# Attention's value matmuls in 16-bit parts

## The edit

The turned probabilities are kept as two fp16 parts: ScalarE copies the bank to a high part, VectorE subtracts that part from the bank and stores the low part. The values are kept as three bf16 parts, which GpSimd makes in four steps in place of one copy. TensorE multiplies the high part with all three and the low part with two, five matmuls per key block, all added up in the same place. TensorE waits for the low part where it waited for the copy. The turned sink probabilities get a float32 tile of their own, which ScalarE copies.

```diff
-        v_one = sf("v_one", [P, 2, 2, BLOCKS, DV])
+        v_one = [sf(f"v_one{q}", [P, 2, 2, BLOCKS, DV], BF16) for q in range(3)]
+        v_rest = sf("v_rest", [P, 2, BLOCKS, D])
...
-        pt = sf("pt", [P, BLOCKS, 4 * P])
+        pt_hi = sf("pt_hi", [P, BLOCKS, 4 * P], FP16)
+        pt_lo = sf("pt_lo", [P, BLOCKS, 4 * P], FP16)
+        sink_t = sf("sink_t", [P, P])
...
-                nc.gpsimd.tensor_copy(v_one[:, i % 2, :, :, 0:D], v_raw[:, i % 2]).then_inc(v_ready, 1)
+                parts = [piece[:, i % 2, :, :, 0:D] for piece in v_one]
+                nc.gpsimd.tensor_copy(parts[0], v_raw[:, i % 2]).then_inc(v_step, 1)
+                pool.wait_ge(v_step, 3 * i + 1)
+                nc.gpsimd.tensor_tensor(v_rest[:], v_raw[:, i % 2], parts[0], ALU.subtract).then_inc(v_step, 1)
+                pool.wait_ge(v_step, 3 * i + 2)
+                nc.gpsimd.tensor_copy(parts[1], v_rest[:]).then_inc(v_step, 1)
+                pool.wait_ge(v_step, 3 * i + 3)
+                nc.gpsimd.tensor_tensor(parts[2], v_rest[:], parts[1], ALU.subtract).then_inc(v_ready, 1)
...
-            def copy_turned(t):
+            def columns(u):
+                return 2 * P if u == 0 else 4 * P
+
+            def high_turned(t):
                 i, u = t // BLOCKS, t % BLOCKS
                 act.wait_ge(turned, t + 1)
-                if i >= 1:
-                    act.wait_ge(pv_done, t - BLOCKS + 1)
-                nc.scalar.copy(pt[:, u, :], pt_bank[t % 2][:]).then_inc(copied_act, 1)
+                if t < UNITS:
+                    if i >= 1:
+                        act.wait_ge(pv_done, t - BLOCKS + 1)
+                    nc.scalar.copy(pt_hi[:, u, 0:columns(u)], pt_bank[t % 2][:, 0:columns(u)]).then_inc(pt_high, 1)
+                if u == 0 and i >= 1:
+                    if i >= 2:
+                        act.wait_ge(pair_summed, i - 1)
+                    nc.scalar.copy(sink_t[:], pt_bank[t % 2][:, 2 * P:3 * P]).then_inc(sink_copied, 1)
...
-            def copy_first(i):
...
-            def copy_third(i):
...
+            def low_turned_probs(t):
+                u = t % BLOCKS
+                w = 2 * P if u == 0 else 4 * P
+                dve.wait_ge(pt_high, t + 1)
+                if t >= BLOCKS:
                     dve.wait_ge(pv_done, t - BLOCKS + 1)
+                if u == 0 and t > 0:
+                    dve.wait_ge(sink_copied, t // BLOCKS)
+                nc.vector.tensor_tensor(pt_lo[:, u, 0:w], pt_bank[t % 2][:, 0:w], pt_hi[:, u, 0:w],
+                                        ALU.subtract).then_inc(pt_low, 1)
...
-                    if u == 2:
-                        copy_first(i)
-                    elif u == 4 and i >= 1:
+                    if 2 <= t < UNITS + 2:
+                        low_turned_probs(t - 2)
+                    if u == 4 and i >= 1:
                         normalize(i - 1)
-                    elif u == 5 and t < UNITS:
-                        copy_third(i)
...
-            def wait_copied(t):
...
+            def wait_split(t):
+                if t < UNITS:
+                    pe.wait_ge(pt_low, t + 1)
...
-                        last = nc.tensor.matmul(dst, pt[:, u, n * P:(n + 1) * P], v_one[:, i % 2, a, kb, :],
-                                                start=u == 0, stop=False, skip_group_check=True)
+                        for step, (p, q) in enumerate(((pt_hi, 0), (pt_hi, 1), (pt_hi, 2), (pt_lo, 0), (pt_lo, 1))):
+                            last = nc.tensor.matmul(dst, p[:, u, n * P:(n + 1) * P], v_one[q][:, i % 2, a, kb, :],
+                                                    start=u == 0 and step == 0, stop=False, skip_group_check=True)
                         n += 1
...
-                pe.wait_ge(copied_dve, len(BY_DVE) * (i + 1) + 1)
+                pe.wait_ge(sink_copied, i + 1)
...
-                    last = nc.tensor.matmul(o_bank[a][:, 2 * DV:BLOCKS * DV], pt[rows, 0, 2 * P:3 * P],
+                    last = nc.tensor.matmul(o_bank[a][:, 2 * DV:BLOCKS * DV], sink_t[rows, :],
```

More of the change, by code:

```diff
@@ L219, in attention_to_experts_program @@
         turned = sem("turned")
-        copied_act = sem("copied_act")
-        copied_dve = sem("copied_dve")
+        pt_high = sem("pt_high")
+        pt_low = sem("pt_low")
+        sink_copied = sem("sink_copied")
+        v_step = sem("v_step")
         sink_packed = sem("sink_packed")
@@ L309, in attention_to_experts_program @@
         CONSTS = 5
-        BY_DVE = (0, 3)
-        BY_ACT = tuple(u for u in range(BLOCKS) if u not in BY_DVE)
         W2_BY_DVE = 2
@@ L494, in _ @@
             nc.gpsimd.memset(mask[:], 0.0)
-            nc.gpsimd.memset(v_one[:], 1.0)
+            nc.gpsimd.memset(v_one[0][:], 1.0)
+            nc.gpsimd.memset(v_one[1][:], 0.0)
+            nc.gpsimd.memset(v_one[2][:], 0.0)
             nc.gpsimd.memset(p_sink[:], 0.0)
@@ L632, in exp @@
                                          bias=s_min[:, i % 2, u, a:a + 1], scale=-1.0).then_inc(exp_done, 1)
-            def copy_turned(t):
+            def columns(u):
+                return 2 * P if u == 0 else 4 * P
+            def high_turned(t):
                 i, u = t // BLOCKS, t % BLOCKS
                 act.wait_ge(turned, t + 1)
-                if i >= 1:
-                    act.wait_ge(pv_done, t - BLOCKS + 1)
-                nc.scalar.copy(pt[:, u, :], pt_bank[t % 2][:]).then_inc(copied_act, 1)
+                if t < UNITS:
[6 more added lines that the diff above has]
+                    nc.scalar.copy(sink_t[:], pt_bank[t % 2][:, 2 * P:3 * P]).then_inc(sink_copied, 1)
             def band_attention():
-                for t in range(UNITS + 1):
+                for t in range(UNITS + 2):
                     if t < UNITS:
                         exp(t)
-                    if t > 0 and (t - 1) % BLOCKS in BY_ACT:
-                        copy_turned(t - 1)
+                    if t > 0:
+                        high_turned(t - 1)
             def all_keys_head(n, b, h):
@@ L774, in mask_min @@
                                                    ).then_inc(masked, 1)
-            def copy_first(i):
[L777 to L780, removed]
-                    dve.wait_ge(pv_done, t - BLOCKS + 1)
-                    dve.wait_ge(pair_summed, i - 1)
-                nc.vector.tensor_copy(pt[:, 0, lo:hi], pt_bank[t % 2][:, lo:hi]).then_inc(copied_dve, 1)
-            def copy_third(i):
[L786 to L790, removed]
+            def low_turned_probs(t):
[3 more added lines that the diff above has]
+                if t >= BLOCKS:
+                    dve.wait_ge(pv_done, t - BLOCKS + 1)
+                if u == 0 and t > 0:
+                    dve.wait_ge(sink_copied, t // BLOCKS)
+                nc.vector.tensor_tensor(pt_lo[:, u, 0:w], pt_bank[t % 2][:, 0:w], pt_hi[:, u, 0:w],
+                                        ALU.subtract).then_inc(pt_low, 1)
             def normalize(i):
@@ L1179, in turn @@
                 if t >= 2:
-                    wait_copied(t - 2)
+                    wait_split(t - 2)
                 if t < UNITS:
@@ L1199, in values @@
                         pe.wait_ge(pair_out, i)
-                wait_copied(t)
+                wait_split(t)
                 n = 0
```

## The computation

```python
scores = scale * np.matmul(q, k.transpose(0, 1, 3, 2))
keep = is_sink | in_window            # 4 sinks, window of 128
scores = np.where(keep, scores, -1000000000.0)
scores = scores - np.max(scores, axis=-1, keepdims=True)
a = np.exp(scores)
a = a / (np.sum(a, axis=-1, keepdims=True) + 1e-09)
return np.matmul(a, v).astype(np.float32)
...
x = _moe_ref(x=x, **moe_kwargs)
return _moe2_ref(x=x, **moe2_kwargs)
```

## Baseline

| | us |
|---|---|
| median of 3 runs | 1171.48 (1170.9 to 1171.53) |
| the profiled execution, its own time | 1169.48 |
| its span | 1167.6 |
| TensorE busy, whole span | 1099.3 (94%) |
| weight loads busy | 912.5 (78%) |
| VectorE busy | 426.1 (36%) |
| ScalarE busy | 386.0 (33%) |
| GpSimd busy | 127.2 (11%) |
| share of the value matmuls' line in the chain that ended last | 7% |

### Profiler output for the unedited kernel

How to read it: one execution, slowest core, us unless ns; L and a number is a source line. 1 busy time by engine, 2 the same in 40 slices (tenths; PEclk the granted TensorE clock), 3 DMA queues, 4 the chain that set the end, 5 groups by cost and what they waited for, 6 DMA issues and landing times.

```text
span 1167.6 us, 17935 instructions
## 1 busy us (share of the span) xinstructions
PE 1099.3 (94%) x6226; PEld 912.5 (78%) x6227; DVE 426.1 (36%) x1054; ACT 386.0 (33%) x754; POOL 127.2 (11%) x155
## 2 busy tenths in 40 slices
PE   6999999945999999999977999999999999999998
PEld 4777777624888998899966887887887887887886
DVE  4545555584122233222336333223323223323222
ACT  3555555513112233211433442222222222222222
POOL 4000000028100012000214231000000100000000
PEclk9999999966999999999998999999999999999999
DMA  7565560537931215111112002001000100000000
GB/s 242 162 204 175 169 207 11 218 106 280 401 114 36 72 36 180 59 49 36 36 62 65 1 20 81 10 1 47 27 1 36 36 0 36 0 0 36 1 1 36
DMA packets 44419, 95.92 MB, mean 82 GB/s; under 512 B 7376, under 2 KB 11472, under 8 KB 43856
## 3 DMA queue, kind: packets, MB, share of 16 engines
q1 hardware_dynamic: 40368, 82.14, 20.9%
q0 software_dynamic: 4000, 13.11, 3.4%
HBM read 54.35 MB, written 40.89 MB: 82 GB/s over the span
## 4 chain that ended last, share of the span: by engine, by line
PE 89%; DVE 3%; DMA 2%; ACT 2%; POOL 1%; issue 1%; POOLq 0%; SPq 0%; DVEq 0%; ACTq 0%
PE banks L1405 21%; PE banks L1391 21%; PE banks L1340 13%; PE banks L1353 12%; PE banks L1205 7%; PE banks L1167 5%; PE banks L1186 5%; DMA w_raw<-in_w 2%; PE banks L1292 1%; PE banks L1328 1%; PE banks L1378 1%; PE banks L1216 1%; DVE g_lo L1134 1%; DVE g L1131 1%; ACT relu L737 1%
## 5 line engine op out<-in xcount | busy, mean ns | idle before, releaser
L1131 DVE SCALAR_TENSOR_TENSOR g<-relu,banks 128x512 f32<-128x512 f32 x96 | 66.1, 688 | 286.1 <-ACT relu L737 286.1
L737 ACT ACTIVATE relu<-banks,three 128x512 f32<-128x512 f32 x96 | 66.1, 689 | 294.2 <-PE banks L1391 294.2
L1405 PE MATMUL banks<-w_out_hi,g_hi 128*128 128x512 f32 x384 | 152.7, 398 | 2.9 <-DVE g_lo L1134 2.9
L1391 PE MATMUL banks<-yt_hi,w_in_hi 128*128 128x512 f32 x384 | 149.5, 389 | 1.5 <-DVE yt_lo L1113 1.5
L1405 PE MATMUL banks<-w_out_lo,g_hi 128*128 128x512 f32 x384 | 149.8, 390 | 0.0
L1405 PE MATMUL banks<-w_out_hi,g_lo 128*128 128x512 f32 x384 | 149.7, 390 | 0.0
L1391 PE MATMUL banks<-yt_hi,w_in_lo 128*128 128x512 f32 x384 | 149.5, 389 | 0.0
L1391 PE MATMUL banks<-yt_lo,w_in_hi 128*128 128x512 f32 x384 | 149.4, 389 | 0.0
L1340 PE MATMUL banks<-xe_hi,w_hi 128*128 128x256 f32 x448 | 128.8, 287 | 6.2 <-DVE xe_lo L1065 4.3
L1340 PE MATMUL banks<-xe_lo,w_hi 128*128 128x256 f32 x448 | 127.7, 285 | 0.0
L1340 PE MATMUL banks<-xe_hi,w_lo 128*128 128x256 f32 x448 | 127.6, 285 | 0.0
(11 more groups left out here) (189 smaller groups left out, 1624.0 us busy)
## 6 DMA issues: line engine op xcount, KB each, us to landing
qk_raw<-in_qk_t SPq DMA_DIRECT2D x16, 778.0 KB, 5.7
w_raw<-in_w SPq DMA_DIRECT2D x24, 512.0 KB, 12.3
x_sorted<-zeros SPq DMA_DIRECT2D x20, 512.0 KB, 7.0
xe<-x_sorted SPq DMA_DIRECT2D x14, 512.0 KB, 4.0
y_sorted<-ye SPq DMA_DIRECT2D x14, 512.0 KB, 3.0
v_raw<-in_v SPq DMA_DIRECT2D x16, 384.0 KB, 8.2
x_plain<-x_all SPq DMA_DIRECT2D x4, 1536.0 KB, 13.0
out_y<-od SPq DMA_DIRECT2D x6, 1024.0 KB, 4.3
```

What stands on the lines that cost most here:

```text
L737: nc.scalar.activation(relu3[:, j % 2, :], bank[j % 2][:], ACT.Relu, bias=three[:]).then_inc(f_relu, 1)
L1131: nc.vector.scalar_tensor_tensor(g6[:, j % 2, :], relu3[:, j % 2, :], 6.0, bank[j % 2][:], ALU.min, ALU.mult).then_inc(g6_ready, 1)
L1391: last = nc.tensor.matmul(bank[j % 2][:], w[:, c, j * P:(j + 1) * P], y[:, p, c, :], start=n == 0, stop=n == 3 * KC - 1)
L1405: last = nc.tensor.matmul(bank[4 + r][:], g[:, j % 2, r * P:(r + 1) * P], w[:, j, :], start=j == 0 and n == 0, stop=j == J2 - 1 and n == 2)
```

## On the chip

The edit cost 0.72% of the run time.

The changed kernel takes 1179.68 us (median of 18 runs, 1167.71 to 1186.82); the kernel before takes 1169.88 us (18 runs, 1167.64 to 1171.7). Two of the 18 runs, 1185.51 and 1186.82 us, count as slow and are left out of the ratio, which is 1.0072 with a 95% interval of 1.0055 to 1.0088 (the other 16 runs have a median of 1178.68 us). The spread has grown too: 4 us before, 16 us after over those 16 runs.

What follows compares the result with a forecast made beforehand. TensorE was taken to bound the attention, with weight loads setting the value matmuls' spacing. From 1171.5 us, minus 20 for those matmuls, plus 5 for the longer chain, gave 1156.5 us; predicted 1157 us, range 1142 to 1185.

Steps and rivals of the forecast that it cites:

- 20 us gained in the value matmuls: Attention's value matmuls: five instructions at about 36 ns, 180 ns per key block, 58 ns less; 20 us over 352 blocks.
- a longer chain through ScalarE and VectorE: Attention: turned block to values through ScalarE then VectorE, normalization behind one more subtraction; 0.3 us per pair, 5 us in all.
- Paid in full, as long as the other engines keep up.: Attention: TensorE, busy all 30.00 us from 90 to 120 us, sets the pace; VectorE and ScalarE stay under it.
- strongest rival: Value matmuls: 16-bit load hidden no better, 59 ns spacing, 297 ns per key block, 21 us more, 1192 us; slower 0.24.

Runs made afterwards that it cites:

- the smaller blank fill: The changed kernel, with the blank fill of the three value parts before the attention writing only the 65th column of each block; 1176.55 us, ratio 1.0057.

## Looking back

### Why the forecast was wrong

The forecast was 1157 us: 20 us gained in the value matmuls, 5 us lost to a longer chain through ScalarE and VectorE. Measured were 1179.68 us in place of 1169.88. That this lies inside the stated range of 1142 to 1185 us is luck, for nothing in the forecast's sum or its rival stands for what cost the time.

**The main cause.** TensorE stood still five times in the attention, 11.2 us in all, where its new, longer stream of instructions met data loads. A key block became ten instructions (five matmuls, five weight loads) within about 150 ns in place of four within 230. Four of the waits, 2.3 to 3.0 us, fell among value matmuls and one of 0.9 us among the turned blocks behind them, each for nothing that the profile shows. With the half clock that followed two of them they make up most of the 18.7 us by which disturbed pairs were longer, and that nearly cancels the attention's gain of 20.4 us. With a start 2.7 us later the attention ended 0.9 us behind the one before, and the layers behind it lost another 7.6 us (below). With the five products made by two wide matmuls, the same columns and the same chain of waits, none of these waits was left, every pair took 10.92 or 10.93 us and the kernel 1151.25 us. With the five matmuls kept and the data loads taken away, the same stream passed the same five places without a break, and twelve pairs took 11.14 us each. So the stream of five narrow matmuls and the data traffic are both needed. That it is the fetch of instructions that comes late beside the data is inferred, from four things: the waits stand at the same five matmuls in two traces, where the smaller blank fill had moved every one of them in time; each ends 1.2 to 1.6 us behind a 16 KB packet of instructions; data then fill the DMA engines (94.3% around the first wait); and the profile names no releaser. Whether it takes the faster draw or only the larger number of packets was not separated.

**"Paid in full, as long as the other engines keep up."** This is the step that failed. Since TensorE sets the pace, the forecast took what the value matmuls save to be paid in full. It asked whether VectorE, ScalarE and GpSimd could follow, and they could: some 1.5 us of waits on them in the whole attention. It never asked whether TensorE could be supplied with instructions, and so put at nothing the five waits, 11.2 us, and what followed from them.

**The size of the gain was right.** The forecast took the spacing to fall to 36 ns per instruction and the pair to save 58 ns per key block. An undisturbed pair is 1.28 us shorter, over 22 key blocks 58 ns each. The composition differs a little: inside a bunch of value matmuls the spacing fell further, to about 30 ns, while a whole bunch of 40 took 1.31 us, 33 ns each. The Trainium skill, "TensorE: Matmul & The Clock Gate", section "Weight-path perf modes — Fast Weight Load (FWL) and DoubleRow", says that a load of 128 weights is sped up by itself when the type isn't fp32; the traces agree, 98 ns per load against 192 in float32. The forecast's strongest rival, a 16-bit load that hides no better and makes the spacing 59 ns, is therefore not what made the kernel slower.

**The 5 us for the longer chain** through ScalarE and VectorE were too many. The waits on these two engines were some 1.5 us in all, and with the wide matmuls, the chain unchanged, no pair varied by more than 0.01 us.

**Nothing behind the attention was in the sum.** There the profiled execution lost 7.6 us on unchanged code. The up matmuls of the experts waited 3.8 us on "issue" in place of 0.5, and the granted clock was 0.91 in place of 1.00 from 300 to 320 us. Padding the kernel before with as many instructions, and changing nothing else, brought such a wait up as well: 7.3 us. So the longer program costs there too, 4.5 us from the experts' first up matmul until their layer is done (349.3 us in place of 344.8). Another 2.7 us are lost in the dense layer, and the padded kernel loses the same there (546.8 us in both, 544.1 before). What sets the size of the wait, from 2.6 to 7.3 us over four kernels, stays open.

**The start was missed too.** Two more blank fills on GpSimd moved the first matmul from 10.03 to 12.71 us. With the fills cut to the column of ones it started at 8.98 us; in the median (1176.55 us) this couldn't be told from the scatter.

### What to carry to other kernels

Count instructions as well as columns: where matmuls are short and the program is straight-line, splitting one float32 matmul into several 16-bit ones raises the rate at which TensorE draws instructions (here from 4 per 230 ns to 10 per 150), and here that stream broke off in five places beside data loads. If the parts of one operand can stand side by side, one wide matmul does the work of three, for the same columns; here two in place of five were worth 28 us, though the products must then be added up elsewhere, which that run left out. In a profile, an idle TensorE whose wait ends with "issue", in the middle of a group that no semaphore divides, is the sign to look for, and the clock in the next stretches belongs to its price.

### What was not expected of the hardware

Two of the five breaks in TensorE's stream cost well over their own length. One of them: the pair with a single wait of 2.26 us at 90 us took 15.76 us, 4.6 more than the 11.14 of an undisturbed pair, and the pair behind it 13.28 us. The granted clock in between, stretches of 3 us:

```profile
core 0: us, PE busy (x) PEld busy (x) DVE busy (x) ACT busy (x) POOL busy (x), PEclk, DMA share, GB/s
90.00:93.00 3.00, 2.67 (x20) 1.87 (x19) 0.55 (x3) 0.00 (x0) 1.64 (x2) 0.53 0.05 16
93.00:96.00 3.00, 3.00 (x12) 1.72 (x12) 1.68 (x7) 1.78 (x4) 2.85 (x3) 0.50 0.00 0
96.00:99.00 3.00, 3.00 (x14) 1.34 (x11) 2.64 (x8) 1.02 (x4) 0.35 (x1) 0.50 0.06 8
99.00:102.00 3.00, 3.00 (x42) 2.49 (x42) 1.80 (x6) 2.56 (x6) 0.21 (x1) 0.76 0.98 212
```

TensorE worked through these stretches at 0.50, that is 1.2 GHz, from the wait until about 101 us. A wait of 3.04 us at 143 us left the clock at 1.00 and its pair took 14.35 us, 3.2 more than 11.14, so the drop does not follow every wait.

Nor was it expected that a longer stream in one part of a program shows in another: with 18 more packets of instructions, all through matmuls added to the attention, the largest single wait on "issue" of the padded kernel was in the expert layer, 7.1 us.
